# TensorE's rest moved inside the branch, the second expert tile turned ahead of the idle tiles, the fourth routing batch chosen a step sooner

## What was changed

On TensorE the whole of the normal path (experts and feed-forward) now lies inside the branch; ScalarE and VectorE have two experts inside it (`HEAD = 2`) and the rest behind it. The columns of the idle tiles are read from the table ahead of their use. `gate(0)`, `turn(1)` and `gate(1)` now come before the idle tiles, and the last idle tile's release is waited for only in expert 1. The second tile's load, and so the idle tiles' loads behind it, wait until the first tile has landed. In the attention, `choose(3)`, `mark` and `run` come at step 3 of the last period instead of step 4, the fifth batch stays at the end of the steps, and one filler ahead of the last `turn_back` is gone, as are three of the four at the head of the expert stage.

```diff
             tensor(pe):                       # attention, after its last step
-            keep_busy(1)
             turn_back(LAST - 1)
             routing.ranks(pe, s, 4, banks[4])
             keep_busy(1)
...
             last(p, c):                       # attention, VectorE
-                if c >= 4 and p == G - 1:
-                    if c == 5:
-                        routing.place(dve, s, 3, banks[3], link)
-                    choose(c - 1)
-                    routing.mark(dve, s, c - 1, link)
-                    routing.run(dve, s, c - 1)
+                if c == 3 and p == G - 1:
+                    choose(3)
+                    routing.mark(dve, s, 3, link)
+                    routing.run(dve, s, 3)
...
-            routing.place(dve, s, 4, banks[4], link)
-            choose(5)
-            routing.mark(dve, s, 5, link)
-            routing.run(dve, s, 5)
-            routing.place(dve, s, 5, banks[5], link)
+            routing.place(dve, s, 3, banks[3], link)
+            for b in (4, 5):
+                choose(b)
+                routing.mark(dve, s, b, link)
+                routing.run(dve, s, b)
+                routing.place(dve, s, b, banks[b], link)
             routing.tabulate(dve, s, pC, thr, at, valid, tt, more, link)
...
             sp.wait_ge(after["sent"], 16 * routing.NT)
-            for e in range(2):
-                load_x(sp, last[f"xt_in{e}"], e, slice((e + 1) * REGION, (e + 1) * REGION + TILE))
+            load_x(sp, last["xt_in0"], 0, slice(REGION, REGION + TILE))
+            sp.wait_ge(last["xt_in0"], 16)
+            load_x(sp, last["xt_in1"], 1, slice(2 * REGION, 2 * REGION + TILE))
             for k in range(FIRST_IDLE):
                 sp.dma_start(idle[:, k], tile_rows(slice(k * TILE, (k + 1) * TILE))).then_inc(s[f"idle_in{k // 4}"], 16)
...
+            def idle_free(k):
+                pe.wait_ge(last["idle_act"], k + 1)
+                pe.wait_ge(s["idle_dve"], k + 1)
+
             def turn_idle(k):
                 pe.wait_ge(s[f"idle_in{k // 4}"], 64)
+                if k == 1:
+                    pe.wait_ge(last["xT_out"], 2)
                 if k >= 2:
-                    pe.wait_ge(last["idle_act"], k - 1)
-                    pe.wait_ge(s["idle_dve"], k - 1)
+                    idle_free(k - 2)
                 for c in range(NK):
                     for i in range(2):
-                        mm = pe.transpose((pX, pY)[k % 2][:, c, i * SUB:(i + 1) * SUB],
+                        mm = pe.transpose((pY, pX)[k % 2][:, c, i * SUB:(i + 1) * SUB],
                                           idle[:, k, i, c * 128:(c + 1) * 128], ident[0:SUB, 0:SUB])
                 mm.then_inc(s["idle_turned"], 1)
 
-            def first(P):
-                turn(P, 0)
-                up(P, 0)
-
-            def rest(P):
-                gate(P, 0)
-                for e in range(E):
-                    if e > 0:
-                        up(P, e)
-                    if isinstance(P.r, int) and e == 0:
-                        for k in range(FIRST_IDLE):
-                            turn_idle(k)
-                        pe.wait_ge(P["idle_act"], FIRST_IDLE)
-                        pe.wait_ge(s["idle_dve"], FIRST_IDLE)
+            def run(P):
+                turn(P, 0)
+                for e in range(E):
+                    up(P, e)
+                    if e == 0:
+                        gate(P, 0)
+                    if isinstance(P.r, int) and e == 1:
+                        idle_free(FIRST_IDLE - 1)
                     if e + 1 < E:
                         turn(P, e + 1)
                         gate(P, e + 1)
                     elif not isinstance(P.r, int):
                         turn(P, IDLE)
+                    if isinstance(P.r, int) and e == 0:
+                        for k in range(FIRST_IDLE):
+                            turn_idle(k)
+                        idle_free(FIRST_IDLE - 2)
                     down(P, e)
...
-            if part == "first":
-                keep_busy(4)
-                first(last)
-            if part == "rest":
-                rest(last)
+            if part == "last":
+                keep_busy(1)
+                run(last)
...
+        HEAD = 2
+
         def scalar(act, part):
...
-            def rest(P):
-                for e in range(E):
+            def run(P, es):
+                for e in es:
+                    if e == 0:
+                        soft(P, 0)
                     for i in range(NP):
                         relu(P, e, i)
                         if i == 0 and e + 1 < E:
                             soft(P, e + 1)
+                        if isinstance(P.r, int) and e == 0 and i == 0:
+                            ats = [column(act, idle_column(k)) for k in range(FIRST_IDLE)]
                     if isinstance(P.r, int) and e == 0:
                         for k in range(FIRST_IDLE):
-                            keep_idle(P, k)
+                            keep_idle(P, k, ats[k])
...
             if part == "first":
-                soft(last, 0)
+                run(last, range(HEAD))
             if part == "rest":
-                rest(last)
+                run(last, range(HEAD, E))
...
         def vector(dve, part):
...
+            def run(r, P, es):
+                if 0 in es:
+                    turned(P, 0)
+                    gates(P, 0)
+                    if isinstance(P.r, int):
+                        ats = [column(dve, idle_column(k)) for k in range(FIRST_IDLE)]
+                    gates(P, 1)
+                    spread(P, 0)
+                for e in es:
                     if e + 1 < E:
                         turned(P, e + 1)
                         spread(P, e + 1)
+                    if isinstance(P.r, int) and e == 0:
+                        for k in range(FIRST_IDLE):
+                            keep_idle(k, ats[k])
+                        dve.wait_ge(P["idle_act"], FIRST_IDLE)
                     if e + 2 < E:
                         gates(P, e + 2)
...
         def _(pe):
             att_run[2](pe)
             with pe.If(odd(pe) < 1):
-                exp_run[2](pe, "first")
+                exp_run[2](pe, "last")
+                ffn_run[1](pe)
             with pe.Else():
...
                 exp_run[2](pe, "passes")
-                exp_run[2](pe, "first")
-            exp_run[2](pe, "rest")
-            ffn_run[1](pe)
+                exp_run[2](pe, "last")
+                ffn_run[1](pe)
```

More of the change, by code:

```diff
@@ L1498, in body @@
             def body(r, P):
-                first(P)
-                rest(P)
+                run(P)
             if part == "passes":
                 passes(pe, body, lambda: pe.matmul(pX[0:1, 0, 0:1], ident[:, 0:1], ident[:, 0:1], start=True, stop=True))
-            if part == "first":
-                keep_busy(4)
-                first(last)
-            if part == "rest":
-                rest(last)
+            if part == "last":
+                keep_busy(1)
+                run(last)
+        HEAD = 2
         def scalar(act, part):
@@ L1523, in relu, with keep_idle @@
                     .then_inc(P["h_out"], 1)
-            def keep_idle(P, k):
-                at = column(act, idle_column(k))
+            def keep_idle(P, k, at):
                 act.wait_ge(s["idle_turned"], k + 1)
@@ L1529, in keep_idle @@
                     act.wait_ge(P["idle_act"], k)
-                act.activation(kept[:, 0:2, bass.ds(at, TILE)], (pX, pY)[k % 2][:, 0:2, 0:TILE], ACT.Copy)\
+                act.activation(kept[:, 0:2, bass.ds(at, TILE)], (pY, pX)[k % 2][:, 0:2, 0:TILE], ACT.Copy)\
                     .then_inc(P["idle_act"], 1)
-            def rest(P):
-                for e in range(E):
+            def run(P, es):
+                for e in es:
+                    if e == 0:
+                        soft(P, 0)
                     for i in range(NP):
@@ L1538, in rest @@
                             soft(P, e + 1)
+                        if isinstance(P.r, int) and e == 0 and i == 0:
+                            ats = [column(act, idle_column(k)) for k in range(FIRST_IDLE)]
                     if isinstance(P.r, int) and e == 0:
                         for k in range(FIRST_IDLE):
-                            keep_idle(P, k)
+                            keep_idle(P, k, ats[k])
             def body(r, P):
-                soft(P, 0)
-                rest(P)
+                run(P, range(E))
             if part == "passes":
@@ L1587, in keep, with keep_idle @@
                     .then_inc(P["kept"], 1)
-            def keep_idle(k):
-                at = column(dve, idle_column(k))
+            def keep_idle(k, at):
                 dve.wait_ge(s["idle_turned"], k + 1)
@@ L1593, in keep_idle @@
                     dve.wait_ge(s["idle_dve"], k)
[L1594 to L1606, removed]
-                for e in range(E):
```

(10 more changed lines are left out.)

## What the kernel has to compute

```python
x = attention(q, k, v, a_re, a_im)        # gated linear attention, (4*768, 384), D=48, 32 heads
do_compute = x @ w_skip > 0               # tokens that are "active"
e_idx = argmax(x @ w_gate, axis=1)        # one of 8 experts, for active tokens
p = softmax(x @ w_gate)[e_idx]
x[active] += p * (relu(x @ w1[e_idx]) @ w2[e_idx])   # others ("idle") stay as they are
h = x @ w_in                              # 384 -> 2048
out = (h * sigmoid(h)) @ w_out            # 2048 -> 384
```

## Baseline

| | |
|---|---|
| median of 3 runs | 869.35 us (868.01 to 870.92) |
| the profiled execution's own time | 868.92 us |
| its span | 867.1 us |
| TensorE busy | 822.5 us, 95% of the span |
| VectorE, ScalarE, GpSimd busy | 359.8, 343.6, 158.9 us |

### Its profile

One profiled execution on the slowest core, in us unless ns is written; L12 is line 12 of the kernel. 1 busy time (PEld: TensorE's weight loads), 2 busy tenths in 40 slices (PEclk: granted clock), 3 DMA queues, 4 the chain that ended last, 5 costly groups with the idle time before them and its releaser, 6 DMA issues.

```text
span 867.1 us, 13013 instructions
## 1 busy us (share of the span) xinstructions
PE 822.5 (95%) x5092; PEld 734.6 (85%) x5092; DVE 359.8 (41%) x674; ACT 343.6 (40%) x636; POOL 158.9 (18%) x196
## 2 busy tenths in 40 slices
PE   1399999999999989999999999999999999999997
PEld 0278888888897679999998999999989999989997
DVE  1588888889785222243213132132132132132112
ACT  6888988897642021111112222222222222222221
POOL 3111122623304144454100001001001001001001
PEclk9899999999998889999999999999999999999999
DMA  9999799566632758999630001001001001001000
GB/s 170 153 191 254 89 137 127 109 98 84 171 132 87 194 161 213 241 241 255 154 74 0 1 1 37 1 1 37 0 1 37 1 1 37 1 0 37 1 1 36
DMA packets 174996, 77.30 MB, mean 89 GB/s; under 512 B 152424, under 2 KB 168136, under 8 KB 174928
## 3 DMA queue, kind: packets, MB, share of 16 engines
q1 hardware_dynamic: 170000, 60.55, 34.8%
q0 software_dynamic: 4928, 15.84, 7.1%
HBM read 60.81 MB, written 15.59 MB: 88 GB/s over the span
## 4 chain that ended last, share of the span: by engine, by line
PE 91%; DVE 3%; issue 2%; ACT 2%; DMA 1%; POOL 0%; DVEq 0%; SPq 0%; ACTq 0%; POOLq 0%
PE f_pU L1740 23%; PE f_pO L1746 23%; PE e_pY L1457 8%; PE e_pH L1443 8%; PE sc L549 5%; PE kvp L563 4%; PE yp L581 3%; PE yp L583 2%; PE sc L599 2%; PE tq L531 2%; PE tk L536 2%; PE cs L506 2%; PE cs L519 1%; PE cs L520 1%; DMA ring<-in_a_im 1%
## 5 line engine op out<-in xcount | busy, mean ns | idle before, releaser
L1740 PE MATMUL f_pU<-f_xT,wi 128*128 128x512 f32 x864 | 215.1, 395 | 0.8 <-DVE f_xT L1681 0.8
L1746 PE MATMUL f_pO<-wo,gT 128*128 128x384 f32 x1152 | 213.8, 336 | 0.0
L1746 PEld LDWEIGHTS f_pO<-wo,gT 128*128 128x128 f32 x1152 | 202.6, 188 | 7.5
L1740 PEld LDWEIGHTS f_pU<-f_xT,wi 128*128 128x128 f32 x864 | 161.3, 188 | 32.5 <-DVE f_xT L1681 1.2
L1697 DVE TENSOR_TENSOR gT<-g,gT 128x512 fp32r<-128x512 f32 x96 | 66.4, 692 | 286.5 <-ACT gT L1724 286.5
L1719 ACT ACTIVATE g<-f_pU 128x512 f32<-128x512 f32 x96 | 57.5, 599 | 298.3 <-PE f_pU L1740 298.3
L1687 POOL DMA_INDIRECT out<-o,row_of x24 | 24.1, 1004 | 425.1 <-DVE o L1708 418.7
L1443 PE MATMUL e_pH<-e_xT,ring 128*128 128x224 f32 x384 | 74.3, 353 | 1.2 <-DVE e_xT L1575 1.0
L1457 PE MATMUL e_pY<-hT,ring 128*128 128x224 f32 x384 | 74.1, 353 | 0.0
L1443 PEld LDWEIGHTS e_pH<-e_xT,ring 128*128 128x128 f32 x384 | 72.5, 190 | 1.8 <-issue 1.2
L1457 PEld LDWEIGHTS e_pY<-hT,ring 128*128 128x128 f32 x384 | 72.1, 190 | 0.0
(11 more groups left out here) (180 smaller groups left out, 980.0 us busy)
## 6 DMA issues: line engine op xcount, KB each, us to landing
ring<-in_moe_w SPq DMA_DIRECT2D x16, 1536.0 KB, 10.7
ring<-in_a_re SPq DMA_DIRECT2D x8, 576.0 KB, 8.2
ring<-in_a_im SPq DMA_DIRECT2D x8, 576.0 KB, 8.8
ring<-in_q SPq DMA_DIRECT2D x8, 576.0 KB, 8.1
ring<-in_k SPq DMA_DIRECT2D x8, 576.0 KB, 8.7
vraw<-in_v SPq DMA_DIRECT2D x8, 576.0 KB, 5.4
xs<-zero SPq DMA_DIRECT2D x9, 343.9 KB, 8.4
part<-in_moe_w_in POOLq DMA_DIRECT2D x12, 256.0 KB, 7.1
```

The source lines that it names most:

```text
L1740: mm = pe.matmul(pU[f % 2][:, :], wi[:, pw, c, f * 128:(f + 1) * 128], xT[b % 2][:, px, c, :], start=(k == 1), stop=(k == NK * len(TERMS)))
L1746: mm = pe.matmul(pO[t][:, 0:DM], gT[f % GB][:, pg, t * 128:(t + 1) * 128], wo[:, pw, f, :], start=(f == 0 and k == 0), stop=(f == NF - 1 a ...
```

## Expected

TensorE was taken as the bound, with the first down product's start deciding. 869.35 - 3.5 (attention's tail) - 7 (first turn to down product) + 1 (idle tiles' landing) = 859.9 us; predicted 860.0, between 856.5 and 864.5.

## Timing with the edit

Run time went down by 0.82%.

| | before | changed |
|---|---|---|
| median | 869.0 us (868.01 to 870.92, 4 runs) | 862.36 us (860.59 to 863.24, 4 runs) |
| the profiled execution: its time, its span | 868.92, 867.1 us | 860.59, 858.8 us |
| ratio to before | | 0.9918, 95% interval 0.9895 to 0.9942 |
| VectorE's last table entry | 286.85 us | 284.31 us |
| first tile's turn | 291.54 us | 288.21 us |

The kernel became 7.1 us faster by the ratio. The profiled execution of the changed kernel is the fastest of its four, so the 8.3 us by which its span is shorter are somewhat more than the 6.6 us between the medians.

A forecast was written before the change was run, and what follows sets the result against it.

The forecast's parts named there:

- Where the time ends: From the first down product on, TensorE runs without a gap, so its start, 317.56 us before, is what counts.
- TensorE's stall: Where TensorE leaves the branch, it stands 3.15 us for issue; with its rest inside the branch this goes.
- Idle tiles: Eight idle tiles before the first down product: 0.75 us each, 6 us instead of 9.5, so 3.5 us saved.
- The first up product: In the first up product, a ScalarE stall costs 0.5 us, counted as saved.
- the 6 us that I forecast behind the first turn: From first tile's turn to first down product, 26.0 us before: 7 us saved, 1 us against for later idle-tile loads.
- The idle tiles' landing: Idle tiles, now loaded after the first tile has landed, may hold TensorE 1 us.
- The attention's tail: End of attention: table, last scatter and first tile's turn come 3.5 us sooner, from wait 1.5, filler 0.8, clock 1.2.
- the 0.8 us of the filler: Filler ahead of the last turn back, 1.58 us, only about 0.8 us overlapping a wait: removal counted as 0.8 us.
- the 1.5 us wait: TensorE's 1.56 us wait for the fourth batch's running counts ends by choosing that batch a step sooner: 1.5 us.
- the delay of the last state update: In the attention, the early choice's 2.2 us of VectorE work delays the state update by well under 1 us.
- The way to the other side: TensorE rests before the first tile, up product and idle tiles run at half rate: 13 us more, 873 us; slower 0.03.

## Afterwards

### Why the prediction was right, and where it was too high

**The main cause.** Most of the gain of 7.1 us comes from where the three engines' programs are cut: they now leave the branch where nobody waits for it. Before, each left it between the first tile and the idle tiles, and stood there for "issue": TensorE 3.15 us behind the first up product, ScalarE 6.03 us, VectorE 6.51 us. Moving these cuts alone, with nothing else changed, gave 5.1 us by the ratio (0.9941; 869.89 to 863.14 us by the medians). Putting TensorE's cut alone back into the changed kernel took the whole gain away (ratio 1.0008). The attention's part alone gave 1.6 us; what is left for the order, the loads and the columns is less than the intervals can tell from nothing.

Why an exit costs this much stays open. One queue of kind "instruction" in the profile moves 0.69 MB in 42 packets, about 16 KB each, which fits programs that are fetched over DMA in blocks; that an exit waits for such a block was not seen directly. The Trainium skill, "Runtime: NRT & Kernel Launch", "Instruction fetch mechanics", says that a taken branch to code outside the current window forces a DMA fetch of the target page before execution goes on. The traces agree on the place: long stalls stand at the exits. They do not tie its length to the load on the DMA engines. ScalarE and VectorE stood 6.0 and 6.5 us at a DMA share of 1.06, but TensorE's 3.15 us fell at a share of 0.01, and VectorE stood 5.16 us at 0.59 with TensorE alone moved inside.

**Where the time ends.** I said that TensorE runs without a gap from the first down product on. Right: that product came 8.57 us sooner, and the span ended 8.3 us sooner. In all fourteen traces the time from that product to the end is 549.5 to 550.3 us.

**TensorE's stall.** I priced it at 3.15 us plus what a lowered clock takes from the idle tiles, and gave the whole to TensorE's move. The size was right, the reason half right. TensorE moved inside alone gained nothing (ratio 1.0017), as VectorE then held it 4.78 us amid the idle tiles. TensorE left outside alone lost everything (ratio 1.0008), with a stall of 5.60 us. I treated ScalarE's and VectorE's exits as a matter of slack later on, when bringing them away from the idle tiles was a condition of the gain.

**Idle tiles.** Forecast 0.75 us each, 6 us in all, instead of 9.5; measured 5.95 us, at a clock of 1.00. That came out as worked out from ScalarE's 0.54 us and the handovers.

**The first up product.** I counted 0.5 us saved there from ScalarE's stall. From its first matmul to its end it took 10.3 us, against 9.8 before: the stall went, and ScalarE's eight column reads (4.5 us in a row) took its place. With the new wait of 1.02 us for the gates, ahead of turning the second tile, this is 2.1 us worse than forecast; the 1 us that I allowed for the idle tiles' landing was not used. What is left, 1.1 us, is near the 0.8 us between the 6 us that I forecast behind the first turn and the 5.24 us measured.

**The idle tiles' landing.** I allowed 1 us of waiting for the loads of the idle tiles, which now start later. In the changed kernel TensorE did not wait for it. It lay just beneath: with the column reads moved ahead of the first relu TensorE waited 1.14 us for it, and with the old order 1.47 us. The new order covers the time that the later loads cost.

**The attention's tail.** Forecast 3.5 us; the two traces show 3.33 us to the first tile's turn. But this pair holds a tail that ran at half the clock from 274 us on against one at the full clock up to 280 us. By the ratios the tail alone gave 1.6 us and taking it back cost 2.1 us; at the full clock the table came only 0.6 us sooner, on average over the traces. The term was mis-sized by about a factor of two: for the 0.8 us of the filler nothing shows (putting it back changed nothing clear of noise), and the 1.5 us wait was partly given back. I had put the delay of the last state update by the early choice at well under 1 us. VectorE works 2.5 us on that choice, its last score product (`SK`) starts 2.95 us behind TensorE's instead of 1.16, and TensorE then waits 0.78 us for YT. This term's 1.4 to 1.9 us are the largest part of the 2.4 us between the forecast 860.0 and the measured 862.36 us.

**The way to the other side.** I named a rest of TensorE ahead of the first tile that halves the clock in the up product and the idle tiles and costs 13 us. It did not happen in the changed kernel's trace. In four variants that waited 1.6 to 2.1 us for that tile part of the up product's first matmuls ran at half the clock, the first 24 in 6.46 us instead of 4.8 in two of them (the first 12 in 3.98 and 4.21 us instead of 2.52 in the others); in five others with waits of 1.4 to 1.7 us they did not. So the risk was real and its price 1.5 to 1.7 us, not 13 us. Whether it took part in the slower runs of the changed kernel was not seen.

### What to carry to other kernels

A long stall for "issue" just behind the end of a branch is worth moving to where the engine has slack, and the other engines' stalls at the same branch must go with it, or the next one takes its place. An exit that falls into a wait which is there anyway (here that for the first tile's landing) costs little: with ScalarE and VectorE leaving at once only 0.82 us showed. And when a wait goes, read what stands 1 us beneath it (here a load's landing, register reads ahead of a relu, the clock after a rest) before counting the gain.

### What the runs showed of the hardware that I had not expected

- An engine can stall for issue a second time after an exit: with TensorE alone moved inside, VectorE stood for 6.83 us and, 4 us later, for another 5.16 us. One trace shows it; its cause is open.
- A stall at an exit does not need busy DMA engines: TensorE's 3.15 us before fell at a DMA share of 0.01.
- In the changed kernel VectorE leaves the branch behind its second expert and stalls again, unseen by the end:

```profile
352.36 0.86 DVE L1579 COPY e_xT<-e_pX 128x672 f32<-128x672 f32 x1 [6.05 <-issue]
```

- Reading one column of the table into a register costs ScalarE's sequencer about 0.55 us, 0.28 us of it the load. VectorE's eight reads appear in the changed kernel as 4.56 us of "issue" ahead of 295.44 us, so not every piece with that name is a stall for code.
- In thirteen of the fourteen traces, all but that of the kernel before, ScalarE stood about 4 us for something outside the core's own queues near 265 us, also in kernels whose attention is unchanged. Its cause stays open; it makes the attention's tails comparable only among those thirteen.
